# Late weight loads issued from ScalarE's DMA queue instead of SyncE's, with a new nominal order

### What does this kernel compute?

```python
# q, k, v: 4 batches, 8 heads, 576 positions, 64 wide; all float32
scores = where(block_i >= block_j, q @ k.T / 8, -1e9)      # blocks of 64 positions
x = softmax(scores) @ v                                    # to 2304 tokens x 512
h = x @ w_in                                               # 512 -> 1024
solu = h * softmax(h)
ln = (solu - mean) / sqrt(var + 1e-6) * g_ln
x2 = ln @ w_out                                            # 1024 -> 512
h2 = x2 @ w2_in                                            # 512 -> 2048
out = (h2 * tanh(log1p(exp(h2)))) @ w2_out                 # 2048 -> 512
```

### What was edited?

The function `load_w` moves from SyncE's program to ScalarE's, with the same waits and the same transfer, for pieces 5 to 23. Pieces 0 to 4 are still issued by SyncE. The numbers of warm transposes change (238 in eleven steps before, 240 in ten after), and all nominal times are new, so the order of steps on every engine may differ.

```diff
-WARM = (28, 45, 21, 8, 21, 10, 14, 7, 18, 28, 38,)
+WARM = (28, 45, 20, 9, 20, 16, 8, 18, 30, 46,)
...
 TIMES = {
-        "warm": (150, 744, 1355, 1697, 1889, 2867, 3075, 3848, 4007, 4300, 4705),
+        "warm": (150, 744, 1355, 1683, 1889, 2837, 3181, 3877, 4164, 4586),
...
-        "load_w": (1909, 2283, 2846, 2529, 4862, 5319, 5740, 5829, 6220, 6349, 5925, 5877, 6973, 7607, 7021, 8244,
-        8692, 9435, 9873),
+        "load_w": (2089, 2318, 2760, 3911, 4866, 5323, 5702, 5844, 6327, 6635, 6009, 6118, 6952, 7616, 7807, 8196,
+        9024, 9350, 10043),
...
@@ SyncE's walk through the plan
-                if kind == "load_w" and of[0] >= 5:
-                    load_w(*of)
...
@@ ScalarE's program
+            def load_w(piece):
+                room, n = room_of(piece)
+                if n > 1:
+                    wait_split(act, ROOMS[room][n - 2])
+                elif 4 <= room < 6:
+                    act.wait_ge(ln_lo, TPG)
+                elif 6 <= room < 8:
+                    act.wait_ge(x2_done, 2)
+                act.dma_start(raw_of(piece), w[piece]).then_inc(w_in[room], 16)
...
             for kind, *of in PLAN:
+                if kind == "load_w" and of[0] >= 5:
+                    load_w(*of)
```

More of the change, by code:

```diff
@@ L249 @@
 TIMES = {
-        "warm": (150, 744, 1355, 1697, 1889, 2867, 3075, 3848, 4007, 4300, 4705),
-        "score": (739, 1351, 1693, 2822, 3352, 4039, 4737, 5254, 5684, 6294, 6834, 7493, 9838, 10559, 11475, 12261,
[3 rows of a table removed]
-        "max": (828, 1452, 1780, 2933, 3437, 4111, 4988, 5340, 5842, 6507, 6947, 7819, 10151, 10727, 11615, 12696,
[3 rows of a table removed]
-        "exp": (873, 902, 931, 960, 988, 1023, 1057, 1091, 1510, 1550, 1589, 1634, 2093, 2133, 2172, 2217, 3054,
[9 rows of a table removed]
-        "invert": (1139, 1702, 2316, 3220, 4083, 4961, 5304, 5814, 6193, 6859, 8476, 9742, 10926, 11587, 12194,
[3 rows of a table removed]
@@ L273 @@
[L273 to L277, removed]
[7 rows of a table removed]
-        "low": (1339, 1372, 1887, 2032, 2065, 2104, 2515, 2547, 2580, 2619, 3737, 3896, 4358, 4404, 5075, 5120,
[7 rows of a table removed]
@@ L293 @@
-        "turn": (1447, 2157, 2672, 3963, 4470, 5187, 5566, 6094, 6847, 8454, 9309, 10938, 11210, 11962, 12812,
[3 rows of a table removed]
-        "value": (1868, 2882, 3084, 4332, 5330, 5556, 6773, 8363, 8431, 9693, 9761, 11420, 12206, 12867, 13540,
[3 rows of a table removed]
-        "x_high": (2046, 3171, 7843, 9900, 13763, 14211, 17031, 21570, 24654, 28951, 31524, 35280, 38360, 42146,
-        45626, 46102, 49756, 53216, 56902, 60615),
-        "x_low": (2143, 3330, 8242, 9961, 13966, 14272, 17092, 21632, 24715, 28991, 31585, 35494, 38421, 42834,
@@ L304 @@
-        45666, 46164, 50015, 53277, 56982, 60655),
-        "load_q": (838, 2331, 2798, 3094, 7493, 9655, 12938, 13593, 14921, 14969, 22405, 28018, 28066, 33782, 35370,
-        42142, 43667, 43715),
+        "warm": (150, 744, 1355, 1683, 1889, 2837, 3181, 3877, 4164, 4586),
+        "score": (739, 1351, 1679, 2816, 3257, 3939, 4649, 5261, 5722, 6256, 6855, 7478, 9758, 10825, 11482, 12536,
[3 rows of a table added]
+        "max": (828, 1438, 1767, 2987, 3446, 4090, 4995, 5347, 5849, 6343, 6959, 8899, 10159, 10919, 11840, 12625,
[3 rows of a table added]
@@ new lines @@
+        "exp": (873, 902, 931, 960, 988, 1023, 1057, 1091, 1497, 1536, 1576, 1621, 1950, 2137, 2177, 2221, 3108,
[9 rows of a table added]
+        "invert": (1139, 1702, 2310, 3297, 4176, 4967, 5311, 5821, 6316, 6932, 8468, 9712, 10986, 11647, 12305,
[3 rows of a table added]
+        "scale": (1185, 1219, 12990, 13023, 27983, 28016, 43634, 43817),
+        "pad": (132, 1022, 2395, 3005, 3183, 5643, 5955, 10919, 10934, 13059, 13194, 13836, 14363, 15189, 20027,
+        20331, 22227, 22636, 27802, 28597, 29339, 33970, 34378, 36340, 36891, 41726, 41958, 43618, 43812, 45684,
@@ new lines @@
+        48523, 49155, 50965, 51269, 56262, 56590),
+        "high": (1272, 1303, 1760, 1795, 1830, 1869, 2366, 2401, 2558, 2598, 3492, 3660, 4272, 4317, 5007, 5052,
[7 rows of a table added]
+        "low": (1339, 1372, 1873, 1905, 2051, 2090, 2592, 2624, 2656, 2695, 3746, 3791, 4365, 4410, 5081, 5127,
[7 rows of a table added]
+        "turn": (1447, 2144, 2749, 3858, 4654, 5210, 5573, 6405, 7202, 8834, 9245, 10946, 11269, 12056, 12767,
[3 rows of a table added]
+        "value": (1888, 2876, 3180, 4247, 5337, 6332, 6795, 8743, 8811, 9422, 9841, 11427, 12083, 12615, 13548,
[3 rows of a table added]
@@ L307 @@
+        "x_high": (2041, 3268, 8438, 9929, 14016, 14301, 17100, 20670, 24392, 28948, 31278, 35592, 38484, 42143,
+        44686, 46104, 49883, 53315, 56929, 60651),
+        "x_low": (2129, 3329, 8500, 9990, 14069, 14363, 17162, 20875, 24454, 28988, 31339, 35653, 38546, 42730,
+        44727, 46165, 50113, 53504, 57082, 60691),
+        "load_q": (838, 1648, 2950, 3175, 7154, 9446, 13633, 13681, 14322, 14956, 22728, 27769, 27874, 34145, 34893,
+        42865, 42953, 43832),
         "q_first": (490,),
-        "q_high": (1126, 2458, 2704, 3806, 8247, 11568, 12350, 14069, 14293, 21618, 27288, 27475, 33372, 33506,
@@ L309 @@
-        41072, 42602, 42941, 47662, 47714),
-        "q_low": (1279, 2658, 3019, 7412, 9580, 12789, 13452, 14643, 14781, 22265, 27819, 27879, 33642, 35289,
-        42067, 43152, 43491, 47729, 50831),
+        "q_high": (1126, 1989, 2266, 4210, 8786, 11768, 12625, 14043, 14524, 21762, 27006, 27734, 32867, 33028,
+        40977, 42514, 43416, 47133, 47625),
+        "q_low": (1279, 2734, 2794, 7072, 9351, 12718, 12778, 14216, 14596, 22653, 27222, 27800, 33079, 33415,
+        42790, 42878, 43757, 47930, 48815),
@@ L312 @@
         "k_first": (359, 550),
         "v_first": (596, 836),
[L314 to L319, removed]
@@ L320 @@
-        44474, 45628),
-        "g_scale": (1432,),
-        "load_w": (1909, 2283, 2846, 2529, 4862, 5319, 5740, 5829, 6220, 6349, 5925, 5877, 6973, 7607, 7021, 8244,
-        8692, 9435, 9873),
-        "w_high": (687, 1178, 1355, 1679, 1923, 2266, 2756, 3484, 4564, 5439, 5673, 6289, 6383, 6832, 6982, 7199,
-        7554, 7696, 8058, 8152),
-        "w_low": (1589, 1919, 2203, 2401, 4716, 5173, 5552, 5683, 6080, 6221, 6393, 6685, 7119, 7298, 7479, 7592,
-        7706, 7946, 8302, 8564),
-        "w2_split": (8677, 9294, 9847, 10406),
@@ L329 @@
-        "solu_in": (2224, 2354, 2484, 2613, 3412, 3542, 3671, 3801, 9424, 9554, 9911, 10041, 10170, 10300, 10430,
[6 rows of a table removed]
-        "softmax_exp": (2945, 4095, 10362, 11032, 17498, 18155, 24920, 25580, 31937, 32486, 38900, 39449, 46516,
-        47046, 53835, 54483, 61028, 61577),
-        "weigh": (3079, 4217, 10586, 11447, 17620, 18278, 25097, 25832, 32059, 32609, 39022, 39572, 46638, 47333,
-        53957, 54605, 61150, 61700),
-        "squares": (3232, 4370, 10739, 11620, 17773, 18503, 25249, 26010, 32212, 33263, 39175, 39724, 46791, 47486,
@@ L341 @@
-        54110, 54758, 61303, 61852),
-        "variance": (3390, 4456, 10954, 11894, 17761, 18744, 25298, 26113, 32200, 33271, 39223, 40091, 47034, 47474,
-        54098, 55154, 61291, 61954),
-        "root": (3449, 4529, 11141, 11977, 17915, 18811, 25486, 26390, 32354, 33424, 39317, 40169, 47154, 47628,
-        54252, 55232, 61445, 62012),
-        "norm_ln": (3523, 4585, 11316, 12063, 18143, 18859, 25568, 26438, 32475, 33472, 39437, 40217, 47202, 47789,
-        54471, 55280, 61565, 62060),
@@ L348 @@
-        "ln_high": (3661, 4723, 11453, 12402, 18281, 18996, 25844, 26576, 32882, 33609, 39575, 40355, 47340, 48155,
-        54608, 55455, 61703, 62486),
-        "ln_low": (3783, 4847, 11708, 12510, 18446, 19465, 25972, 26742, 32990, 33718, 39712, 40650, 47616, 48263,
-        54916, 55649, 61840, 62594),
-        "turn_ln": (4089, 4975, 11836, 12638, 18574, 19592, 26100, 26870, 33118, 33845, 39840, 40791, 47744, 48391,
-        55044, 55777, 61968, 62722),
-        "solu_out": (5396, 5760, 5892, 6023, 6154, 6370, 6502, 6633, 13138, 13269, 13400, 13672, 13803, 13935,
[8 rows of a table removed]
@@ L363 @@
-        "table": (7377, 9527, 14848, 16743, 21765, 24349, 28977, 31106, 36069, 38164, 43833, 45814, 50844, 52893,
-        57620, 60400, 62047),
-        "mish_in": (6969, 7100, 7231, 7362, 7567, 7698, 7829, 7961, 8092, 8223, 8508, 8639, 8770, 9031, 9162, 9293,
[9 rows of a table removed]
-        "mish": (7506, 7648, 7958, 8351, 8571, 8791, 9182, 9479, 14978, 15122, 15385, 15673, 15909, 16171, 16434,
[4 rows of a table removed]
-        "g_high": (7791, 8005, 8299, 8412, 8680, 8852, 9848, 9947, 15039, 15432, 15721, 15957, 16009, 16481, 16979,
[4 rows of a table removed]
-        "g_low": (7886, 8182, 8416, 8504, 8962, 9407, 11195, 11255, 15105, 15601, 15787, 16022, 16083, 16547, 17152,
[4 rows of a table removed]
@@ L390 @@
-        "mish_out": (8902, 10762, 10892, 11021, 11151, 11280, 11548, 11678, 11807, 11937, 12066, 12339, 12468,
[9 rows of a table removed]
```

(50 more changed lines are left out.)

### What did one profiled run look like?

One profiled execution on the slowest core, in us unless ns is written; L12 is line 12 of the kernel. 1 busy time (PEld: TensorE's weight loads), 2 busy tenths in 40 slices (PEclk: granted clock), 3 DMA queues, 4 the chain that ended last, 5 costly groups with the idle time before them and its releaser, 6 DMA issues.

```text
span 704.4 us, 15428 instructions
## 1 busy us (share of the span) xinstructions
PE 687.5 (98%) x6478; PEld 465.1 (66%) x6478; DVE 385.3 (55%) x784; ACT 383.2 (54%) x800; POOL 66.9 (9%) x90
## 2 busy tenths in 40 slices
PE   8898899999999999999999999999999999999998
PEld 7675684478547864786478646774588457845873
DVE  5989887773575437722763386627552763251110
ACT  6786855565566446444655475656564654451321
POOL 3200055320000000320000000220000000000000
PEclk9998999999999999999999999999999999999999
DMA  8979952893056504830372049520850185003000
GB/s 297 210 177 242 254 146 88 169 179 83 2 71 133 108 3 82 173 81 1 58 154 60 1 91 191 109 50 6 143 93 1 31 149 107 1 1 76 16 1 31
DMA packets 157366, 68.12 MB, mean 97 GB/s; under 512 B 143728, under 2 KB 146288, under 8 KB 157296
## 3 DMA queue, kind: packets, MB, share of 16 engines
q1 hardware_dynamic: 157296, 67.13, 44.7%
HBM read 26.74 MB, written 4.72 MB: 45 GB/s over the span
## 4 chain that ended last, share of the span: by engine, by line
PE 84%; DMA 6%; DVE 5%; ACT 2%; issue 1%; SPq 1%; POOL 0%; ACTq 0%; DVEq 0%
PE banks L832 26%; PE banks L851 24%; PE banks L801 13%; PE banks L814 11%; PE banks L780 5%; PE banks L752 3%; DMA pT<-halves 3%; PE banks L741 2%; DMA w_raw<-w 1%; DVE halves L949 1%; DMA v_raw<-vb 1%; DVE nmax L923 1%; DVE WL L968 1%; ACT prob L1100 1%; ACT halves L1114 0%
## 5 line engine op out<-in xcount | busy, mean ns | idle before, releaser
L832 PE MATMUL banks<-x2T_hi,WH 128*128 128x256 f16 x576 | 157.7, 274 | 0.5 <-DVE x2T_lo L1020 0.3
L832 PE MATMUL banks<-x2T_lo,WH 128*128 128x256 f16 x576 | 157.6, 274 | 0.0
L832 PE MATMUL banks<-x2T_hi,WL 128*128 128x256 f16 x576 | 157.5, 273 | 0.0
L1029 DVE SCALAR_TENSOR_TENSOR gT_lo<-gbuf,gT_hi 128x512 f16<-128x512 f32 x72 | 50.9, 718 | 116.0 <-ACT gT_hi L1186 115.9
L851 PE MATMUL banks<-WH,gT_hi 128*128 128x512 f16 x288 | 109.3, 380 | 0.0
L851 PE MATMUL banks<-WH,gT_lo 128*128 128x512 f16 x288 | 109.2, 379 | 0.0
L851 PE MATMUL banks<-WL,gT_hi 128*128 128x512 f16 x288 | 109.2, 379 | 0.0
L1100 ACT ACTIVATE prob<-banks,nmax 128x64 f32<-128x64 f32 (+8 forms) x144 | 74.8, 527 | 54.7 <-DVE nmax L923 32.0
L1179 ACT ACTIVATE gbuf<-banks 128x512 f32<-128x512 f32 x72 | 43.0, 597 | 101.7 <-PE banks L832 100.2
L814 PE MATMUL banks<-lnT,WH 128*128 128x256 f16 x576 | 97.2, 275 | 0.0
L949 DVE SCALAR_TENSOR_TENSOR halves<-prob,rinv,halves 128x320 f16<-128x320 f32 (+4 forms) x112 | 69.6, 644 | 22.9 <-ACT halves L1114 22.8
(11 more groups left out here) (97 smaller groups left out, 992.3 us busy)
## 6 DMA issues: line engine op xcount, KB each, us to landing
w_raw<-w SPq DMA_DIRECT2D x12, 512.0 KB, 5.2
out<-osb SPq DMA_DIRECT2D x18, 256.0 KB, 2.7
q_raw<-q SPq DMA_DIRECT2D x16, 256.0 KB, 3.9
k_raw<-k SPq DMA_DIRECT2D x12, 288.0 KB, 3.4
v_raw<-va SPq DMA_DIRECT2D x12, 256.0 KB, 2.8
ln_raw<-w SPq DMA_DIRECT2D x6, 512.0 KB, 4.5
own_raw<-w SPq DMA_DIRECT2D x4, 512.0 KB, 4.6
solu<-w SPq DMA_DIRECT2D x2, 512.0 KB, 7.0
```

The costliest lines, as they stand in the source:

```text
L832: mm = pe.matmul(banks[:, MI_BANK[n % 2], G * j:G * (j + 1)], w2i(b, c, m), (x2T_hi, x2T_lo)[a][:, c], start=(c == 0 and i == 0), stop=(c ...
L1029: dve.scalar_tensor_tensor(out=gT_lo[:, 2 * n:2 * n + 2].rearrange("r c n -> r (c n)"), in0=gbuf[:, n % 2], scalar=S_G, in1=gT_hi[:, 2 * n ...
```

### What were the times without the change?

| | before |
|---|---|
| median of the runs | 706.24 us |
| profiled execution, its own time | 706.21 us |
| span of its profile | 704.4 us |
| TensorE busy (matmul) | 687.5 us, 98% |
| VectorE busy | 385.3 us, 55% |
| ScalarE busy | 383.2 us, 54% |
| GpSimd busy | 66.9 us, 9% |
| chain that ended last: PE, DMA, DVE, ACT | 84%, 6%, 5%, 2% |
| DMA engines' mean busy share, us 0 to 145 | 78.6% in the one large queue |

### What did the forecast say?

The prediction took no single engine as the bound from 53 to 88 us, and TensorE as full from 88 us on. Its sum was 706.2 - 2 + 1, about 705.2 us, in a range of 699.5 to 712.5 us.

### Did it help?

The edit cost 1.1% of the run time.

The kernel after takes 716.17 us in the median of 20 runs (707.36 to 724.59), the kernel before 706.67 us in the median of 20 runs beside them (703.76 to 709.0). The ratio of after to before is 1.0106, with a 95% interval of 1.008 to 1.0131. It leaves out the six slowest runs of the kernel after (718.12 us and more), which the median holds, and so it is smaller than the quotient of the medians, 1.0134. The change makes the kernel 1.1 to 1.3% slower and scatters its time over 17 us instead of 5.

A forecast was written before the change was run, and what follows sets the result against it.

The forecast's parts named there:

- What bounds the kernel: First 100 us: from 53 to 88 us nothing alone is the bound; from 88 us on TensorE is full.
- 2 us won: Around 67 to 73 us: freeing weight loads from behind a transposing transfer wins 2 us of 3.7 us of ScalarE idle time.
- 1 us lost: Mostly 50 to 100 us: 19 issues at 0.58 us take 11 us of ScalarE; one in ten microseconds reaches TensorE.
- is taken as neutral: Order of steps on the engines: the new order by itself was given no gain or loss.
- The way to the other side: Loads stall ScalarE, exponentials and high halves reach VectorE late; six loads delayed 1.2 us make 713 us; slower: chance 0.29.

### Why was the prediction wrong?

**The main cause of the measured outcome.** Weight loads in a queue of their own no longer stand in line with the transposes of the attention. They pass amid them and stretch them, and TensorE, which waits for the work behind the transposes, is idle for longer. In the kernel after, one transpose took 9.4 us and another 10.7 us from issue to landing, where the transposes of the same places had taken 4.3 and 8.2 us, and ScalarE stood idle for 5.22 us behind the second. With only the loads put back into SyncE's queue the kernel took 700.09 us, 0.9931 of before; with only the loads moved and the old order kept it took 712.81 us, 1.0119 of before. The Trainium skill's DMA: Bandwidth & Descriptors, section "Issuing engines are not separate DMA queues", says that transfers of different issuing engines run on the same 16 engines and interleave, so that spreading them saves only the time of the issue. With nothing but transfers running, the trace agrees as to the interleaving: the packets of a transpose passed in 7.1 and 8.4 us beside three loads of another queue and in 2.8 us behind three loads of its own. It goes further as to the cost: three loads and a transpose took 10.6 and 11.9 us in two queues against 9.25 and 9.3 us in one.

**What bounds the kernel: right as to the place.** The prediction put the whole effect into the first 100 us. From 110 to 690 us TensorE was busy for 577.42 us before and 577.20 us after; from 0 to 110 us for 98.80 and 95.32 us. It read the granted clock of these stretches and gave it no term in the sum. TensorE stood at the lower clock for 13.6 us after and 10.2 us before, and for 3.4 us with the new order and one queue; between the last and the kernel after, 4.4 of the 11.9 us of their profiles are longer busy time of TensorE.

**"2 us won" by freeing a load from its place behind a transpose: wrong in sign, and the step that failed.** The prediction priced the wait for the load that stands behind a transpose and put nothing for what the transpose loses when the load no longer waits. The wait was real: in the kernel before, that load held the chain for 4.37 us. But the queue's order had protected both. With only the loads moved and the old order kept, that load was issued 4.8 us earlier, amid the transpose, and took 12.3 instead of 4.4 us to land, so that it came 3 us later; the transpose took 14.6 instead of 8.2 us. ScalarE's waits for pieces in `w_raw` in the first 110 us rose from 7.6 to 9.6 us, where 2 us less had been forecast. In the kernel after they fell to 6.2 us, but with the new order and one queue they were 6.3 us as well, so the fall is the order's. The prediction used the nearly full transfer engines only to shrink the gain, and not to ask what an earlier load does to the transfers under way.

**"1 us lost" from 11 us of issues on ScalarE: right in size, for a wrong reason.** The issues took 0.33 to 0.38 us each in ScalarE's queue and ran beside its operations, not 0.58 us of their time; twelve of the nineteen fell between 50 and 100 us, not some fifteen. With nineteen transfers of 1 KB issued at the same places behind the same waits the kernel took 0.9947 of before instead of 0.9931, about 1 us and within the noise. The agreement in size is luck.

**The new order "is taken as neutral": wrong, and without a reason given.** By itself it makes the kernel 0.69% faster (700.09 us). Two of its effects show in the trace of that run: the load that had been issued behind the transpose, at 72.90 us, goes out at 65.48 us ahead of one, and that transpose holds the queue for 3.54 instead of 6.04 us; and from 53 to 88 us TensorE was busy for 32.32 instead of 29.76 us. How much is due to the changed warm transposes was not tried.

**The way to the other side: the place was right, the mechanism only in part.** The prediction named loads that stall ScalarE, by a room or behind a transpose, so that exponentials come late, at a price of 713 us from six delays of 1.2 us. The exponentials did come late, but not because the issues stalled: transfers of 1 KB behind the same waits cost about 1 us. In the kernel after ScalarE was stopped by its wait for a landed transpose, ahead of writing new halves. That 713 us lies near the measured time is luck.

The outcome is thus the difference of two larger ones: about 5 us won by the order and about 12 us lost by the queue (about 15 us by the medians of all runs). How much is lost depends on how loads and transposes happen to meet: in the new order, six loads alone on ScalarE gave 1.0112 of before, and the other thirteen alone 1.0012. The wide scatter of the kernel after (707.36 to 724.59 us, before 703.76 to 709.0) would fit that; no run tries it.

### What carries over to other kernels?

A queue is also a protection. Before a transfer gets a queue of its own, ask which transfers it will then travel amid, and which of the two the engines wait for. Here the engines waited for both, and amid each other both came later. Where the transfer engines are near full, keep bulk loads and the short transfers that everybody waits for in one queue; to get a load out from behind a transpose it was better to issue it earlier in the same queue. When a change does two things, cost both apart: here one gained 0.7% and the other lost 1.8%.

### What did the runs show of the hardware?

- A transpose of 128 x 2048 elements of 16 bits lands 4.3 us after its issue alone, and 10.6 to 11.8 us after it beside three 512 KB loads of the other queue; behind three loads in its own queue it lands 7.9 us after its own issue, and 9.25 us after the first of them is issued.
- Three such loads and a transpose move at 229 and 234 GB/s in one queue and at 184 and 212 GB/s in two, with a recorded share of 0.82 and 0.83, and of 1.00. A full DMA share is no sign of full throughput.
- A 512 KB load issued into a second queue while a transpose was under way took 12.3 us to land, and 4.4 us at its place behind the transpose in one queue.
- The issue of a load took 0.33 us in ScalarE's queue and ran while ScalarE was computing (73.39 us, amid an operation from 72.97 to 74.01 us).
